# Group 8's attention scores in PSUM bank seven, and w_in's first low part ahead of the seventh group's sum

**Profile.** The page is one execution under the profiler, slowest core; times in us unless marked ns, Lnnn a source line. Parts: engine busy times, 40 slices in busy tenths (PEclk is TensorE's granted clock), DMA queues, the critical chain, the costliest instruction groups (busy, mean ns, idle before and its releaser), DMA issues. The chain is left out here.

```text
span 818.9 us, 15977 instructions
## 1 busy us (share of the span) xinstructions
PE 786.8 (96%) x4537; PEld 678.9 (83%) x4538; DVE 470.9 (58%) x1415; ACT 351.0 (43%) x858; POOL 203.5 (25%) x275
## 2 busy tenths in 40 slices
PE   7899999999999999999999999789999999999992
PEld 6788888888888888888889898678888888888871
DVE  6766556775677567756763576834562514325622
ACT  4544444433433443344433225334562635345523
POOL 4666531223121312131211012211111111111111
PEclk9999999999999999999999999999999999999996
DMA  9972223333333243233210711064474416154410
GB/s 200 254 236 47 40 65 90 74 68 63 90 77 63 38 116 88 53 65 94 68 40 1 277 57 33 9 227 136 177 249 134 146 61 224 45 189 161 173 42 18
DMA packets 132292, 87.85 MB, mean 107 GB/s; under 512 B 104994, under 2 KB 106146, under 8 KB 132226
## 3 DMA queue, kind: packets, MB, share of 16 engines
q1 hardware_dynamic: 124386, 74.92, 32.0%
q0 software_dynamic: 4608, 11.32, 4.3%
q10 hardware_dynamic: 3232, 0.79, 0.5%
HBM read 148.68 MB, written 11.46 MB: 196 GB/s over the span
## 5 line engine op out<-in xcount | busy, mean ns | idle before, releaser
L1416 PE MATMUL banks<-xh,win_h 128*128 128x384 f32 x384 | 136.3, 355 | 1.5 <-DVE win_l L1004 0.8
L1418 PE MATMUL banks<-xh,win_l 128*128 128x384 f32 x384 | 128.8, 335 | 0.0
L1417 PE MATMUL banks<-xl,win_h 128*128 128x384 f32 x384 | 128.7, 335 | 0.0
L1072 DVE TENSOR_TENSOR gl<-gf,gh 128x384 fp32r<-128x384 f32 x96 | 54.3, 566 | 107.6 <-ACT gh L786 107.6
L1418 PE MATMUL banks<-wout_h,gl 128*128 128x512 f32 x288 | 114.1, 396 | 0.0
L582 POOL TENSOR_TENSOR sm<-sm,rr 128x384 f32<-128x384 f32 x48 | 48.9, 1019 | 261.0 <-DVE rr L994 261.0
L1417 PE MATMUL banks<-wout_l,gh 128*128 128x512 f32 x288 | 113.7, 395 | 0.0
L1416 PE MATMUL banks<-wout_h,gh 128*128 128x512 f32 x288 | 112.7, 391 | 0.0
L786 ACT CAST gh<-gf 128x384 fp32r<-128x384 f32 x96 | 49.2, 512 | 140.9 <-PE banks L1418 87.6
L779 ACT ACTIVATE gf<-banks 128x384 f32<-128x384 f32 x96 | 47.1, 491 | 141.4 <-PE banks L1418 140.5
L1313 DVE TENSOR_TENSOR hTl<-banks,hTh 128x512 fp32r<-128x512 f32 x48 | 31.1, 686 | 94.9 <-ACT hTh L909 94.8
(11 more groups left out here) (226 smaller groups left out, 1455.0 us busy)
## 6 DMA issues: line engine op xcount, KB each, us to landing
w1raw<-in_moe_w_dram SPq DMA_DIRECT2D x100, 512.0 KB
w2raw<-in_moe_w_dram SPq DMA_DIRECT2D x100, 512.0 KB
x2T<-unit_embeddings SPq DMA_DIRECT2D x20, 256.0 KB, 3.5
junk<-unit_embeddings SPq DMA_DIRECT2D x20, 256.0 KB, 3.3
x_rows<-x SPq DMA_DIRECT2D x6, 768.0 KB, 5.1
wout_raw<-in_moe_w_out_dram SPq DMA_DIRECT2D x4, 1024.0 KB, 7.7
qk<-in_q_dram SPq DMA_DIRECT2D x68, 48.0 KB, 2.2
qk<-in_k_dram SPq DMA_DIRECT2D x64, 48.0 KB, 2.9
```

The lines of the kernel that those rows point to most:

```text
L1072: dve.tensor_tensor(gl[c % 2][:], gf[c % 2][:], gh[c % 2][:], ALU.subtract).then_inc(g_split, 1)
L1416: pe.matmul(to, sh, mh, start=start, stop=False)
L1417: pe.matmul(to, sh, ml, start=False, stop=False)
L1418: return pe.matmul(to, sl, mh, start=False, stop=stop)
```

**Timings so far.**

| what | before |
|---|---|
| median of 3 runs | 821.56 us (820.5 to 823.11) |
| the profiled execution's own time | 820.96 us |
| span of its profile | 818.9 us |
| TensorE matmuls busy | 786.8 us, 96% |
| VectorE busy | 470.9 us, 58% |
| ScalarE busy | 351.0 us, 43% |
| GpSimd busy | 203.5 us, 25% |
| mean granted TensorE clock | 0.987 of full |

**Computes.**

```python
scores = scale * np.matmul(q, k.transpose(0, 1, 3, 2))
mask = (rel >= 0) & (rel < 64)
scores = np.where(mask, scores, -1e9)
attn = np.exp(scores - np.max(scores, axis=-1, keepdims=True))
attn = attn / (np.sum(attn, axis=-1, keepdims=True) + 1e-09)
x = np.matmul(attn, v)             # heads side by side: 2304 x 512
h = x @ w_in                       # 512 x 2048
x = (h - np.tanh(h)) @ w_out       # 2048 x 512
# experts: cosine logits, argmax, softmax gate; w1 512 x 1024, w2 1024 x 512
out[mask] = gate_w[mask, None] * (np.maximum(x[mask] @ w1[e], 0.0) @ w2[e])
```

**Modification.** The scores of group 8 (`FIRST` is 8) go to bank 7, where those of groups 9 and up stay in bank 5. The transposes of group 9 wait for the copies of q and k of groups 0 to 8 (`qk_evacuated`), and no longer for the maxima of groups 0 to 8 (`maxed`). Ahead of the woven part, VectorE makes the low part of w_in's first chunk before it pads and inverts the sums of group 6, and not after.

```diff
         def psS(g):
-            return grouped((1, 2)[g % 2] if g < FIRST else 5)
+            return grouped((1, 2)[g % 2] if g < FIRST else 7 if g == FIRST else 5)
...
             first_w_in_high(0)
+            first_w_in_low(0)
             pad_sum(FIRST - 2)
             invert(FIRST - 2)
...
-            first_w_in_low(0)
             pad_sum(FIRST - 1)
             invert(FIRST - 1)
             first_w_in_high(1)
...
                 if g < FIRST:
                     wait(pe, qk_evacuated, g - 1)
+                elif g == FIRST + 1:
+                    pe.wait_ge(qk_evacuated, g)
                 else:
                     pe.wait_ge(maxed, g)
```

**Outcome.** The edit hardly moved the run time (-0.48%).

| what | before | after |
|---|---|---|
| median of 10 runs each | 821.66 us (819.78 to 823.25) | 818.49 us (816.63 to 820.54) |
| ratio, 95% interval | | 0.9952 (0.9935 to 0.9970) |
| the profiled execution's own time | 820.96 us | 818.46 us |
| span of its profile | 818.9 us | 816.4 us |
| mean granted TensorE clock of it | 0.987 | 0.989 |

The changed kernel is faster by 0.48%, 3.9 us by the ratio and 3.2 us by the medians; 2.0 us had been forecast. In `after` TensorE's code stands two lines lower: L1416 to L1418 became L1418 to L1420, L1365 became L1367, L1375 became L1377.

The account below looks back on a forecast made before the run. Where the change acts, TensorE was taken to be on the path that sets the end. Waits of 1.65 and 0.35 us summed to 2.0 us off 821.56, giving 819.6 us, range 818.2 to 821.6.

Parts of the forecast that it names:

- The wait for the bank: TensorE before transposing group 9's q and k: bank seven for group 8's scores returns nearly all of the 1.65 us.
- The order on VectorE: win_l subtraction of w_in's first chunk ahead of the seventh sum's padding: TensorE starts 0.2 to 0.7 us earlier, taken 0.35.
- its slack: Seventh sum's chain through GpSimd to its transposes: sum up to 0.8 us later, with about that much slack.
- All of it handed to the end: Behind the edits TensorE is busy 22.97 of 23.00 us, so what it gains early reaches the end.
- The sum of the two waits as the whole gain: Whole kernel: 1.65 + 0.35 = 2.0 us, 0.24% of 821.56 us.
- The way to the other side: Subtraction delays group seven's normalisation beyond slack; attention groups slip over 1 us, VectorE waits eat the gain: 822.3 us.

**Why the prediction was right in its direction and short in its size.**

**The wait for the bank: right, a little small.** The forecast was that with group 8's scores in bank seven TensorE would no longer stand 1.65 us before it transposes group 9's q and k. It did not stand at all, and the products behind came 1.87 us closer to the scores (1.02 us instead of 2.89), in the changed kernel and with the bank alone. The forecast took only the idle time that the profile names; the transposes also began 0.16 us ahead of the scores' recorded end, and the next product came 0.07 us closer behind them. The bank change alone measured 819.20 us against 821.51, ratio 0.9973 (0.9956 to 0.9989).

**The order on VectorE: right, a little large.** For making the low part of w_in's first chunk ahead of the seventh group's sum 0.35 us had been set. The subtraction did begin 0.8 us earlier by its place in the program, but it started under GpSimd's multiplication and took 1.20 us instead of 0.66, so TensorE's wait for it fell only from 0.76 to 0.50 us: 0.26 us. With the order alone, the padding of the seventh sum ended 0.61 us later, and TensorE had no wait behind it that the kernel before did not have: its slack held. The order alone measured 1.0002 (0.9983 to 1.0020), which can't be told from nothing. The Trainium skill, in "SBUF — State Buffer", section "Who interferes with whom", states that a VectorE instruction with two SBUF inputs contends with a GpSimd instruction that reads SBUF, and that who issues first decides who waits. The trace agrees: the subtraction took 1.20 us where it began behind a multiplication of GpSimd, and 0.66 us where it began 0.16 us ahead of one.

**All of it handed to the end: right at first, then blurred.** The sentence that what is gained early is handed on rested on TensorE being busy 22.97 of 23.00 us behind the edits. In the first trace of the changed kernel it was busy 23.00 of 23.00 us there, in the second 22.62 and in the third 22.87. In the first trace the lead did last from 45 to 240 us to within 0.04 us. It is not what the end saw, because between 240 and 540 us single executions differ by amounts as large as the gain: 0.44 us lost at about 245 us in two of the three traces of the changed kernel, with the order alone, and in the kernel before with small products put into the wait, but not in the two of the kernel before itself, and 1.5 us around 515 us, where TensorE ran at its lower clock in both traces of the kernel before and not in the first of the changed one.

**The sum of the two waits as the whole gain: the step that failed.** The time of 819.6 us was too high; 818.49 us was measured, and the ratio of 0.9952 makes 817.6 us of the 821.56 the forecast started from. The forecast added 1.65 and 0.35 to 2.0 us, 0.24%, and put everything else at nothing, the clock above all. The traces of the two edits give 1.87 + 0.26 = 2.13 us at the place, and 1.47, 1.81 and 2.13 us by 96 us in three traces of the changed kernel, 1.80 us on average. The measured differences are larger in two comparisons, 0.9952 (0.9935 to 0.9970) in the first and 0.9951 (0.9931 to 0.9970) in the second, and of this size in the third, 0.9976 (0.9967 to 0.9986). Over all 28 timed runs of the changed kernel the mean is 818.37 us, over 75 of the one before it is 821.34 us: 3.0 us apart, with a standard error of some 0.3 us worked out from the scatter of the runs. By comparison the means are 3.0, 3.9 and 2.1 us apart; the last was made on another chip than the second, and there the two waits cover all of it. The two parts alone, 0.9973 and 1.0002, make 0.9975 together, which is the size that was forecast (0.9976). **The main cause of the gain is therefore the wait that bank seven took away, 1.87 us of the 3.0, with 0.26 us for the order; some 0.9 us are not accounted for, and their cause stays open.**

What is known of that rest: part may be TensorE's clock, and part chance. Its mean grant was 0.9880 in the 28 runs and 0.9874 in 65 of the kernel before. Within the kernel before, runs granted 0.985 took 822.6 us and those granted 0.989 took 820.8 us, so 0.0006 are worth some 0.3 us. But runs of both kernels that were granted 0.989 are also 3.0 us apart (820.80 us in 19 runs, 817.76 us in 16), so the clock is not all of it. Two explanations were tested. That the change always keeps the clock up around 515 us fell: a third trace of the changed kernel has that stretch too. That the idle wait itself pulled the clock down behind it found no support beyond one trace: there it happened (37.2 to 40.6 us, 1.55 us lost), but with the wait filled by small products the kernel before stayed at 1.0005 (0.9994 to 1.0016). The part of the run behind 502 us took 316.4 and 316.3 us in two traces of before, and 315.3, 314.6 and 316.0 us in three of the changed kernel, 314.6 us with the order alone and 316.5 us with the bank alone, and 314.2 us with the wait filled; it was the longer wherever two stretches at the lower clock fell between 500 and 540 us and the shorter with one, in either kernel, by some 1.6 us. The three traces with a single stretch in the whole run up to 800 us had a mean grant of 0.989, the five with two 0.986 or 0.987. A grant of 0.989 or more was found in 17 of the 28 runs of the changed kernel and in 25 of 65 of the kernel before. If each of them had one stretch fewer, an estimate from these numbers, that is worth 1.6 x (0.61 - 0.38), some 0.4 us. But with the bank alone it was 5 of 12 runs and with the order alone 2 of 12, so whether the change makes the stretches rarer stays open.

**The way to the other side**, attention groups slipping by over 1 us because their normalisation is held up, did not show. A milder loss did, by another way: in two of three traces VectorE's w_out subtraction, at 35 us, began behind GpSimd's w_in subtraction and took 1.76 and 1.77 us instead of 1.10, and the lead by 96 us was 1.47 and 1.81 us instead of 2.13. In the first of these two TensorE then waited 0.38 us for group 9's maxima.

**What to carry to other kernels.**

Where one PSUM bank takes first transposes and then scores that another engine still has to read, TensorE can't write the next transposes into it. Look for the use at which TensorE stands idle for that: scores put into a bank that is free at that moment took the whole wait away here, with no more work on any engine. Price such a wait from the last instruction before it to the first useful one behind it, and not by the idle time that the profile names (2.89 - 1.02 = 1.87 us against 1.65). And when the expected gain is no larger than what one event moves in a single execution (here 1.5 us for a stretch at the lower clock, 0.4 us for a VectorE copy that starts together with a GpSimd subtraction), give the range more room below: two comparisons of the same kernels gave 0.995, a third 0.998.

**What the runs showed of the hardware.**

- A VectorE copy of 128x64 began within 0.01 us of a GpSimd subtraction in all eight traces. It took 0.20 us in six of them and 0.63 us in two, where it ended 0.05 us behind the subtraction. The recorded start does not tell the two apart: 5 ns behind, it took 0.20 us in two traces and 0.63 us in one. Where it was the long one in the first trace of the changed kernel, everything behind came 0.46 us later than in the kernel before.
- TensorE's clock went to its lower level (granted 0.50) behind an idle wait of 1.64 us in one execution, and not in two others with the same wait (1.65 and 1.64 us). It also fell in the middle of products, at 514.8 us of both traces of before, after the small logit products. The Trainium skill, in "TensorE: Matmul & The Clock Gate", section "HAM oscillation — how this bites in real kernels", ties falls of the clock to idle gaps between bursts of matmuls. The fall at 37.2 us came behind such a gap, but two more traces with the same gap had no fall, and at 514.8 us TensorE had been busy 2.00 of 2.00 us both from 511 to 513 and from 513 to 515 us.
- The same products took 0.52 us at the lower level and 0.33 us at the full one (128x384), and started 0.32 instead of 0.17 us apart.
